# Routing by an inverted permutation: store the tokens unsorted and gather each slot, with turning and scoring inside the products

### What does this kernel compute?

```python
N, D, E, F = 1152, 512, 8, 1024          # second mixture; the first has E = 4

# attention: 2 x 8 heads, 1152 keys, queries pooled in pairs (576 each), head size 64
x = softmax(q_pool @ k.T / 8) @ v        # laid out as (1152, 512)

# first mixture: every token through every expert
p = domain_probs / (domain_probs.sum(-1, keepdims=True) + 1e-09)
x = sum(p[:, e:e + 1] * (np.maximum(x @ w1[e], 0.0) @ w2[e]) for e in range(4))

# second mixture: each token through its best expert
xn = x / (np.linalg.norm(x, axis=-1, keepdims=True) + 1e-06)
en = expert_emb / (np.linalg.norm(expert_emb, axis=-1, keepdims=True) + 1e-06)
logits = xn @ en.T / tau
expert_idx = np.argmax(logits, axis=1)
logits_shift = logits - logits.max(-1, keepdims=True)
probs = np.exp(logits_shift)
probs /= probs.sum(-1, keepdims=True) + 1e-09
gate_w = probs[np.arange(N), expert_idx]
for e in range(E):
    mask = expert_idx == e
    h = np.maximum(x[mask] @ w1[e], 0.0)
    out[mask] = gate_w[mask, None] * (h @ w2[e])
```

### Which lines change?

- The tiles are no longer stored in sorted order. SyncE stores each of the nine tiles in its own order as soon as it is finished (`x_stored`), and the first slot's rows are gathered from there by an index for each row, `source`. Each further slot's rows are gathered in the same way, in place of a plain read. The rows are 512 wide; gate and number are no longer carried in them, and the filler is gone.
- `source` is the inverse of the permutation. VectorE works out each token's rank in its expert, split into a tile number and a spot in the tile, and its slot. GpSimd makes a one-hot matrix of the spots for each token tile (`spots`), VectorE a one-hot of the slots times the token number and times the gate (`vals`), and TensorE multiplies and adds the nine pairs: the result holds, for each spot and slot, the number (plus one) and the gate of the token there. `dest` and `gate` come from it too.
- The prefix sum over token tiles, eight operations of VectorE and two ahead of them, becomes a product with a constant matrix (`preceding`) on TensorE, after one copy of the counts.
- The gate is the reciprocal of the sum of the exponentials, and it is worked out behind the ranks.
- Turning and scoring stand within the products of later tiles (`TURN_AT`); one tile is left to turn behind the last product, instead of three.
- TensorE makes 12 and 14 products of the identity that nobody reads, after the ranks and after the inverse.
- The weights of the second expert to be run are loaded only after the first slot's rows have come (`xr_in`), and VectorE splits half of the first expert's second matrix behind the first slot's rows instead of ahead of them.

```diff
+EARLY_W2 = 2
+TURN_AT = {3: ((4, 0, None),), 4: ((2, 1, 0), (5, 2, 1)), 5: ((2, 3, 2), (5, 4, 3)), 6: ((4, 5, 4),),
+           7: ((4, 6, 5),), 8: ((4, 7, 6),)}
+WARM_RANKED, WARM_GATHERED = 12, 14
...
-ROW = D + 2
+NS = SLOTS + 2
...
-            sp.wait_ge(S["fill_ready"], 1)
-            for t in range(SLOTS + 2):
-                sp.dma_start(rows[t * P:(t + 1) * P, :], filler[:]).then_inc(S["rows_filled"], 16)
...
+            for tt in range(NT):
+                sp.wait_ge(S["l2_free"], L2_BANKS + NT * (E1 - 1) + tt + 1)
+                sp.dma_start(rows[tt * P:(tt + 1) * P, :], acc[:, tt, :]).then_inc(S["x_stored"], 16)
+
+            sp.wait_ge(S["xr_in"], 16)
...
-            def down(e, tt):
...
                 for f in range(FT):
+                    for when, tokens, scored in between:
+                        if f == when:
+                            turn_tokens(tokens)
+                            if scored is not None:
+                                logits(scored)
...
                 for tt in range(TPC, NT):
-                    down(e, tt)
-                    if routing:
-                        turn_tokens(tt - TPC)
-                        if tt > TPC:
-                            logits(tt - TPC - 1)
+                    down(e, tt, TURN_AT[tt] if routing else ())
 
             expert(0, begun=L1_BANKS)
             with pe.Fori(1, E1 - 1) as e:
                 expert(e)
             expert(E1 - 1, routing=True)
-            for tt in range(NT - TPC, NT):
-                turn_tokens(tt)
-                logits(tt - 1)
+            turn_tokens(NT - 1)
+            logits(NT - 2)
             logits(NT - 1)
 
+            def keep_warm(n):
+                for i in range(n):
+                    pe.matmul(L2[2][:, 0:P], ident[:], ident[:], start=True, stop=True)
+
+            pe.wait_ge(S["consts_ready"], 1)
             pe.wait_ge(S["oh_ready"], 1)
+            te = NT * E2
             ohf = onehot[:].rearrange("p t e -> p (t e)")
-            pe.matmul(L1[2][:, 0:NT * E2], tri[:], ohf, start=True, stop=True)
-            pe.matmul(L1[3][:, 0:NT * E2], ones[:], ohf, start=True, stop=True).then_inc(S["rank_ready"], 1)
+            pe.matmul(L1[2][0:te, 0:P], ohf, ones[:], start=True, stop=True).then_inc(S["counts_ready"], 1)
+            pe.matmul(L1[3][:, 0:te], tri[:], ohf, start=True, stop=False)
+            pe.wait_ge(S["counts_copied"], 1)
+            pe.matmul(L1[3][:, 0:te], counts[0:te, :], preceding[0:te, 0:te], start=False, stop=True)
+            pe.matmul(L1[2][:, P:P + E2], counts[0:te, :], preceding[0:te, te:], start=True, stop=True) \
+                .then_inc(S["rank_ready"], 1)
+            keep_warm(WARM_RANKED)
+            pe.wait_ge(S["vals_ready"], 2)
+            for tt in range(NT):
+                pe.wait_ge(S["spots_ready"], tt + 1)
+                last = pe.matmul(L1[0][:, 0:2 * NS], spots[:, tt, :], vals[:, tt].rearrange("p a s -> p (a s)"),
+                                 start=(tt == 0), stop=(tt == NT - 1))
+            last.then_inc(S["inverse_ready"], 1)
+            keep_warm(WARM_GATHERED)
...
             def over_e(v):
                 return v.unsqueeze(2).to_broadcast([P, NT, E2])
 
-            chain(dve.reciprocal(rtau[:], taub[:]))
             dve.wait_ge(S["nx_ready"], 2)
-            chain(dve.tensor_scalar(xnorm[:], xnorm[:], NEPS, None, ALU.add))
+            chain(dve.tensor_scalar(xnorm[:], xnorm[:], NEPS, taub[:, 0:1], ALU.add, ALU.mult))
             chain(dve.reciprocal(rnorm[:], xnorm[:]))
             dve.wait_ge(S["lg_ready"], NT)
             chain(tt_(scaled[:], PM[:, 0:NT * E2].rearrange("p (t e) -> p t e", e=E2), over_e(rnorm[:]), ALU.mult))
-            chain(dve.tensor_scalar(scaled[:], scaled[:], rtau[:, 0:1], None, ALU.mult))
             chain(dve.tensor_reduce(top[:], scaled[:], AX.X, ALU.max))
-            tt_(shifted[:], scaled[:], over_e(top[:]), ALU.subtract).then_inc(S["shift_ready"], 1)
-
             chain(tt_(onehot[:], scaled[:], over_e(top[:]), ALU.is_equal))
             chain(tt_(preferences[:], onehot[:], prefer[:].unsqueeze(1).to_broadcast([P, NT, E2]), ALU.mult))
             chain(dve.tensor_reduce(pick[:], preferences[:], AX.X, ALU.max))
             tt_(onehot[:], preferences[:], over_e(pick[:]), ALU.is_equal).then_inc(S["oh_ready"], 1)
-
-            dve.wait_ge(S["ex_ready"], 1)
-            chain(dve.tensor_reduce(top[:], prob[:], AX.X, ALU.add))
-            chain(dve.tensor_scalar(top[:], top[:], EPS, None, ALU.add))
-            chain(dve.reciprocal(pick[:], top[:]))
-            chain(tt_(prob[:], prob[:], over_e(pick[:]), ALU.mult))
-            chain(dve.tensor_reduce(acc[:, :, D], prob[:], AX.X, ALU.max))
-            chain(dve.tensor_copy(acc[:, :, D + 1], tokno[:]))
+            tt_(shifted[:], scaled[:], over_e(top[:]), ALU.subtract).then_inc(S["shift_ready"], 1)
+
+            te = NT * E2
+            dve.wait_ge(S["counts_ready"], 1)
+            dve.tensor_copy(counts[0:te, :], L1[2][0:te, 0:P]).then_inc(S["counts_copied"], 1)
 
             dve.wait_ge(S["rank_ready"], 1)
-            within = L1[2][:, 0:NT * E2].rearrange("p (t e) -> p t e", e=E2)
-            intile = L1[3][:, 0:NT * E2].rearrange("p (t e) -> p t e", e=E2)
-
-            chain(dve.memset(base[:, :, 0, :], 0.0))
-            chain(dve.tensor_copy(base[:, 0, 1:NT + 1, :], intile))
-            cur, dist = 0, 1
-            while dist < NT:
-                dve.tensor_copy(base[:, 1 - cur, 1:dist + 1, :], base[:, cur, 1:dist + 1, :])
-                chain(tt_(base[:, 1 - cur, dist + 1:, :], base[:, cur, dist + 1:, :],
-                          base[:, cur, 1:NT + 1 - dist, :], ALU.add))
-                cur, dist = 1 - cur, 2 * dist
-            before = base[:, cur]
-
-            chain(tt_(moretiles[:], before[:, NT, :].unsqueeze(2).to_broadcast([P, E2, NT]),
+            dve.wait_ge(S["oh_ready"], 1)
+            chain(tt_(preferences[:], L1[3][:, 0:te].rearrange("p (t e) -> p t e", e=E2), onehot[:], ALU.mult))
+            chain(dve.tensor_reduce(rank[:], preferences[:], AX.X, ALU.add))
+            chain(tt_(above[:], rank[:].unsqueeze(2).to_broadcast([P, NT, NT - 1]),
+                      steps[:, 1:NT].unsqueeze(1).to_broadcast([P, NT, NT - 1]), ALU.is_ge))
+            chain(dve.tensor_reduce(tileno[:], above[:], AX.X, ALU.add))
+            dve.scalar_tensor_tensor(out=spot[:], in0=tileno[:], scalar=-float(P), in1=rank[:],
+                                     op0=ALU.mult, op1=ALU.add).then_inc(S["spot_ready"], 1)
+
+            chain(tt_(moretiles[:], L1[2][:, P:P + E2].unsqueeze(2).to_broadcast([P, E2, NT]),
                       steps[:].unsqueeze(1).to_broadcast([P, E2, NT]), ALU.is_gt))
             chain(dve.tensor_reduce(ntile[:], moretiles[:], AX.X, ALU.add))
             chain(tt_(ntile[:], ntile[:], first1[:], ALU.max))
             chain(tt_(earlier[:], ntile[:].unsqueeze(1).to_broadcast([P, E2, E2]), lessE[:], ALU.mult))
             chain(dve.tensor_reduce(start[:], earlier[:], AX.X, ALU.add))
-
-            chain(tt_(shifted[:], before[:, 0:NT, :], within, ALU.add))
-            chain(dve.scalar_tensor_tensor(out=shifted[:], in0=start[:].unsqueeze(1).to_broadcast([P, NT, E2]),
-                                           scalar=float(P), in1=shifted[:], op0=ALU.mult, op1=ALU.add))
-            chain(tt_(shifted[:], shifted[:], onehot[:], ALU.mult))
-            chain(dve.tensor_reduce(pos[:], shifted[:], AX.X, ALU.add))
-            dve.tensor_copy(posi[:], pos[:]).then_inc(S["pos_ready"], 1)
+            chain(tt_(preferences[:], onehot[:], start[:].unsqueeze(1).to_broadcast([P, NT, E2]), ALU.mult))
+            chain(dve.tensor_reduce(slot[:], preferences[:], AX.X, ALU.add))
+            chain(tt_(slot[:], slot[:], tileno[:], ALU.add))
+            chain(tt_(inslot[:], slot[:].unsqueeze(2).to_broadcast([P, NT, NS]),
+                      slotno[:].unsqueeze(1).to_broadcast([P, NT, NS]), ALU.is_equal))
+            tt_(vals[:, :, 0, :], inslot[:], tokno[:].unsqueeze(2).to_broadcast([P, NT, NS]), ALU.mult) \
+                .then_inc(S["vals_ready"], 1)
+
+            dve.wait_ge(S["ex_ready"], 1)
+            chain(dve.tensor_reduce(expsum[:], prob[:], AX.X, ALU.add))
+            chain(dve.tensor_scalar(expsum[:], expsum[:], EPS, None, ALU.add))
+            chain(dve.reciprocal(gates[:], expsum[:]))
+            tt_(vals[:, :, 1, :], inslot[:], gates[:].unsqueeze(2).to_broadcast([P, NT, NS]), ALU.mult) \
+                .then_inc(S["vals_ready"], 1)
 
             chain(dve.tensor_scalar(active[:], ntile[:], 0.0, None, ALU.is_gt))
             chain(tt_(reached[:], start[:].unsqueeze(1).to_broadcast([P, SLOTS + 1, E2]),
-                      slotno[:].unsqueeze(2).to_broadcast([P, SLOTS + 1, E2]), ALU.is_le))
+                      slotno[:, 0:SLOTS + 1].unsqueeze(2).to_broadcast([P, SLOTS + 1, E2]), ALU.is_le))
```

(110 more changed lines are left out.)

### What did one profiled run look like?

How to read it: one execution, slowest core, us unless ns; L and a number is a source line. 1 busy time by engine, 2 the same in 40 slices (tenths; PEclk the granted TensorE clock), 3 DMA queues, 4 the chain that set the end, 5 groups by cost and what they waited for, 6 DMA issues and landing times.

```text
span 888.3 us, 13132 instructions
## 1 busy us (share of the span) xinstructions
PE 834.4 (94%) x4682; PEld 711.5 (80%) x4683; DVE 398.4 (45%) x644; ACT 311.0 (35%) x509; POOL 240.6 (27%) x220
## 2 busy tenths in 40 slices
PE   6899999999999999999999999999996099999996
PEld 6787878787779898998989998898985078878885
DVE  3576776777665223421314123421414212796235
ACT  2465655556544211220303111220315012775233
POOL 5857877877731000000000000000000400232012
PEclk7999999999999999999999999999998589999999
DMA  7752525243253102200202002200000631586310
GB/s 187 241 137 69 128 71 134 68 114 88 80 173 130 61 1 95 95 1 1 95 0 94 0 0 94 95 1 1 1 1 0 230 114 36 201 320 235 140 43 19
DMA packets 30105, 79.83 MB, mean 90 GB/s; under 512 B 4007, under 2 KB 4007, under 8 KB 30064
## 3 DMA queue, kind: packets, MB, share of 16 engines
q1 hardware_dynamic: 26944, 69.99, 25.6%
q0 software_dynamic: 2960, 8.68, 2.9%
q10 hardware_dynamic: 160, 0.59, 0.3%
HBM read 69.52 MB, written 10.78 MB: 90 GB/s over the span
## 4 chain that ended last, share of the span: by engine, by line
PE 87%; DVE 3%; DMA 3%; issue 2%; POOL 1%; ACT 1%; POOLq 0%; DVEq 0%
PE L L480 23%; PE L L423 22%; PE ring L396 8%; PE scores L362 8%; PE L L595 8%; PE L L569 7%; PE ring L375 6%; DMA xr<-sorted_rows 2%; PE scores L384 1%; POOL sorted_rows L1171 1%; DVE negmax L793 1%; PE L L577 1%; DMA out<-o,destc 1%; ACT a L626 1%; PE L L552 1%
## 5 line engine op out<-in xcount | busy, mean ns | idle before, releaser
L423 PE MATMUL L<-xTh,w1h 128*128 128x384 f32 x384 | 128.5, 335 | 0.0
L423 PE MATMUL L<-xTh,w1l 128*128 128x384 f32 x384 | 128.4, 334 | 0.0
L423 PE MATMUL L<-xTl,w1h 128*128 128x384 f32 x384 | 128.3, 334 | 0.0
L1171 POOL DMA_INDIRECT sorted_rows<-acc,posi x9 | 10.7, 1186 | 414.3 <-DVE posi L984 411.9
L664 ACT ACTIVATE hh<-L 128x384 fp32r<-128x384 f32 x96 | 46.6, 491 | 201.3 <-PE L L423 201.3
L480 PE MATMUL L<-w2h,hh 128*128 128x512 f32 x288 | 114.3, 397 | 0.0
L480 PE MATMUL L<-w2h,hl 128*128 128x512 f32 x288 | 113.8, 395 | 0.0
L480 PE MATMUL L<-w2l,hh 128*128 128x512 f32 x288 | 113.7, 395 | 0.0
L892 DVE SCALAR_TENSOR_TENSOR hl<-L,hh 128x384 fp32r<-128x384 f32 x96 | 52.9, 557 | 123.7 <-ACT hh L664 123.3
L626 ACT ACTIVATE a<-scores,negmax 128x1152 f32<-128x1152 f32 x72 | 87.9, 1221 | 41.0 <-DVE negmax L793 41.0
L793 DVE TENSOR_REDUCE negmax<-scores 128x1 f32<-128x1152 f32 x72 | 97.2, 1350 | 5.0 <-PE scores L362 4.8
(11 more groups left out here) (176 smaller groups left out, 1383.4 us busy)
## 6 DMA issues: line engine op xcount, KB each, us to landing
raw<-in_v SPq DMA_DIRECT2D x48, 512.0 KB, 6.4
raw<-in_w SPq DMA_DIRECT2D x32, 512.0 KB, 5.4
rawK<-in_kT SPq DMA_DIRECT2D x32, 288.0 KB, 4.5
rawQ<-in_qT SPq DMA_DIRECT2D x30, 288.0 KB, 5.8
sorted_rows<-filler SPq DMA_DIRECT2D x19, 257.0 KB, 5.7
V<-in_vr SPq DMA_DIRECT2D x16, 288.0 KB, 3.1
xr<-sorted_rows POOLq DMA_DIRECT2D x15, 257.0 KB
rawQ<-in_qT ACTq DMA_DIRECT2D x2, 288.0 KB, 6.1
```

What stands on the lines that cost most here:

```text
L423: last = pe.matmul(L1[i % L1_BANKS][:, 0:CW], w[:, d, wf], x[:, cols], start=(n == 0), stop=(n == 3 * DT - 1))
```

### How long did it take before?

| | before |
|---|---|
| median of 3 timed runs | 889.45 us (888.01 to 890.19) |
| span of the profiled execution | 888.3 us |
| TensorE matmul busy | 834.4 us, 94% |
| VectorE busy | 398.4 us, 45% |
| ScalarE busy | 311.0 us, 35% |
| GpSimd busy | 240.6 us, 27% |
| TensorE, 655.0 to 673.7 us (last products of the first mixture) | busy 18.70 of 18.70 us, granted clock 1.00 |
| TensorE, 673.7 to 713.0 us (routing) | busy 7.65 of 39.30 us, granted clock 0.59 |
| TensorE, 713.0 to 720.0 us (first slot) | busy 6.34 of 7.00 us, granted clock 0.61 |
| TensorE, 720.0 to 888.0 us (the other slots) | busy 159.22 of 168.00 us, granted clock 0.99 |

### What happened to the run time?

New time over old: 0.9828, so faster.

The changed kernel took 874.29 us in the median of 4 runs (873.55 to 875.87), against 889.42 us for the kernel before (4 runs, 888.01 to 890.19). The ratio is 0.9828, with a 95% interval of 0.9813 to 0.9843. The profiled executions have spans of 874.1 and 888.3 us. They are 14.2 us apart where the medians are 15.1 us apart, since the profiled execution of the changed kernel was the slowest of its four (875.87 us); what follows accounts for the 14.2 us. Issue means here the instruction with which an engine starts a transfer.

The account below looks back on a forecast made before the run. The prediction took TensorE to bound the kernel nearly everywhere except in the routing, where it waits. Its terms summed as 889.45 - 15 (earlier first product) - 2.4 (clock) + 3 (loop) = 875.0 us, range 868 to 881 us.

Parts of the forecast that it names:

- the nine scatters with their landing: Routing, before the first slot's read: removing the scatters, 687.94 to 704.17 us, was to take away 16.2 us.
- this crowding: First slot's read, 6.72 us: it shared the queues with weights, and the change was to remove this.
- the new gather: First slot's rows: issue of 1.0 to 1.9 us after about 0.9 us of starting, landing estimated at 3 us.
- the values for the product (`vals`): Routing, after some 25 small operations at about 0.26 us: `vals` at 688.0 us, the inverse at 690.5 us.
- the forecast 15: First product of the slots: to start near 698.5 us instead of 713.66, 15 us sooner.
- moving turns and scores in among the products: Ahead of the routing, on TensorE: claimed to remove little, 0.5 us, counted within the 15 us.
- The clock in the first slot: First slot's 18 products: unread products keep the clock up, so 4.2 instead of 6.6 us, 2.4 us gained.
- The loop: Slot loop: each read becomes an indirect one on GpSimd behind the output's scatter, 3 us given back.
- The two wrong terms, -2.4 and +3: First slot and loop: 2.4 us gained by the clock kept up, 3 us lost to indirect reads.
- the main term: Routing up to the first product of the slots: 15 us gained by its earlier start.
- its chance of 0.96 for faster: Whole kernel: chance of 0.96 for faster, 0.02 for the same and 0.02 for slower.

### Why was the prediction right in sum, and where three of its terms were not?

**The main cause.** Before, GpSimd scattered nine tiles of tokens into a sorted array, one behind the other, once the row numbers were known, waited until the last had landed, and only then read the first slot back. From the row numbers to that read's issue 17.2 us passed; with a direct gather from unsorted rows, which had been stored while TensorE was still at its products, it is 0.96 us. This is the main cause of the measured outcome. It was tried in the old kernel with eight of the nine scatters left out, so that eight token tiles are missing from the second mixture: the first product of the slots started 16.2 us sooner, 12.4 us of them because the read was issued sooner and 3.8 us because it then ran ahead of the weights, and the kernel took 872.4 instead of 889.7 us. The prediction put the nine scatters with their landing first, at 16.2 us, and had that right: 12.4 us for eight of them, and the 3.84 us that the remaining one with its landing still takes there. That the first product, too, moved by 16.2 us in this run is chance, since 3.8 us of that are the crowding.

**The crowded read.** The old read of the first slot's rows took 6.72 us beside the next expert's weights. With those held back in the old kernel it took 2.95 us, and the kernel 885.66 us instead of 889.66. The prediction named this crowding, though it let both share the queues: the profile has the weights in one queue and the read in another, and what they share are the DMA engines, busy for 0.96 of the time and moving 384 GB/s from 705 to 710 us. It put the new gather at 1.0 to 1.9 us of issue and 3 us of landing; it took 4.27 us, 1.94 for the issue and 2.33 behind it. The wait for the first rows, which the change puts ahead of the loading of weights, was hardly needed for that: in the changed kernel the first load came 10.6 us after that wait was over, and counted from the table of the slots, ready at 692.6 us, the same 10.6 us would put it at 703.2 us (an estimate), while the rows were there at 697.96. The Trainium skill (DMA: Bandwidth & Descriptors, section Anatomy of one DMA — SWDGE (gpsimd) path) gives for a transfer from GpSimd's queue 2.0 us plus its bytes over 436 GB/s, an estimate of 2.6 us for these 256 KB; the undisturbed plain read of 2.95 us agrees nearly, the gather with its longer issue lies above.

**The longer chain of small operations.** Inverting the permutation costs 4.06 us more than working out row numbers did. The prediction had the values for the product (`vals`) at 688.0 us and the inverse at 690.5 us; the values came at 688.8 (numbers) and 689.94 (gates), the product was done at 692.2, and the indices (`source`) stood at 692.7 us. Of this, 0.56 us had been lost before the third expert, by chance, and 1.1 us went to turning and scoring, where a gain of 0.5 was forecast. Two engines then end close together. GpSimd needed 5.42 us for the nine one-hot matrices, up to 691.73 us, and TensorE's product waits for them. But VectorE works through the table of the slots between the values and `source`, up to 692.6 us, without a pause, and the chain that ended last runs through it: the table, placed ahead of `source`, held the gather back by some 0.3 us more than the product did, and quicker one-hot matrices alone could have bought nothing. So the first product came 13.4 us sooner by the clock of the profile, not the forecast 15.

**Turning inside the products: the sign was wrong.** The prediction took moving turns and scores in among the products for 0.5 us gained. TensorE does the same turns and scores, so the last product merely ends later, here at 677.6 instead of 673.1 us. Before, turns and scores of earlier tiles had filled the time in which VectorE made the last sum; now TensorE waits 0.84 us for that sum and has nothing else to do. The stretch grew by 1.11 us. With the old places put back into the changed kernel it shrank by 1.28 us, but nothing was left of that in the total (875.38 against 874.62 us), and where it went is open.

**The clock in the first slot: the gain did not come.** The prediction expected 2.4 us, because unread products would keep TensorE's clock up, and the 18 products of the first slot took 6.71 us, as long as before. The unread products end at about 695.4 us, and the rows come at 697.96. TensorE stood idle in between and again for 1.6 us behind the turning; the granted clock was still 1.00 up to 698.0 us, then fell, and was 0.50, that is 1.2 GHz, from 700.3 to 705.0 us. So the step that failed is the overlap: the unread products end before the gather has landed, and nothing keeps TensorE at work behind the turning. When both gaps were filled with more unread products, but for 0.49 us, the clock stood at 1.00 from 694.2 us on and the 18 products took 4.46 us. This agrees with the Trainium skill (TensorE: Matmul & The Clock Gate, section HAM oscillation), which says that a wait for a transfer between matmuls can bring the clock down for the work behind it. Yet only 1.3 us were left of the gain in the time (873.34 against 874.62 us, intervals that overlap): the clock fell in the midst of the added products, and they held TensorE until 697.97 us, so that the first product came 1.00 us later. What the unread products do earn, some 2 us, lies ahead of the first slot's products: without them the nine inverse products took 4.06 instead of 2.20 us, the turning of the first rows 1.11 instead of 0.71, and the first product of the slots came 2.05 us later.

**The loop: the loss did not come either.** The prediction charged 3 us for indirect reads in the loop, since an indirect store there had taken 3.43 us to issue while weights were split. The gathers in that stretch took 1.20, 1.99 and 1.65 us, TensorE waited 0.6 us for rows in it (1.2 before), and the slots behind the first took 151.53 us against 151.83. Of the four stores in that stretch three took 3.42 us and one 1.14 us, where all four had taken 3.43 us before. VectorE was splitting weights during all of these, the short store included, so that splitting beside it does not by itself make an issue long (the issue of each of the four stores began 0.96 or 0.97 us after a series of three splits had begun), and the duration of the stores was no measure for the gathers. The step that failed is this cost, carried over from stores to gathers; why the durations differ was not tried and stays open.

**The sum.** The two wrong terms, -2.4 and +3, nearly cancelled, and the forecast of 875.0 us fell 0.7 us from 874.29. The closeness is luck: the main term was sound, but the stretch to the first product gave 1.6 us less than forecast (0.56 us of that by chance), the clock 2.5 us less and the loop 3.3 us more. The gain of 1.7% is clear of its interval. It is less than 2%, as was the gain in the prediction's own sum (1.6%); its chance of 0.96 for faster fits that sum only if every gain clear of noise counts as faster.

### What carries over to other kernels?

When rows have to be sorted between two stages, try storing them unsorted as soon as they are made and gathering by the inverse permutation: here nine scatters one behind the other, 16.2 us behind the decision, became one gather, for 4.1 us more of small operations. If unread products are to hold the clock, see in the trace where they end and where the next real product begins: here the clock stayed up across a pause of 0.7 us, and not across the 4.9 us from the last unread product to the first of the slots. And moving an engine's own work ahead of its last product gained nothing here, because that work had covered the time of another engine's last sum.

### What did the runs show of the hardware beyond that?

- The granted clock can fall while TensorE is busy throughout: in the kernel with 25 unread products behind the inverse it was 1.00 from 688.5 to 690.0 us, in the inverse's own products, 0.50 from 690.7 to 693.7 us, in the unread ones, and 1.00 again from 694.2 us. TensorE had paused for 0.49 us before 688.49 us and was busy for all of the time from there to 697.9 us. With 14 in their place, in the changed kernel, the clock stayed at 1.00 from 689.0 to 697.9 us, pauses of 0.71 and 2.56 us included.
- Where within the first slot the clock rises differs between executions: the same 18 products took 6.71 and 6.01 us in two profiles of one kernel, and 7.20, 6.69, 5.96 and 5.74 us in others where TensorE had waited ahead of them.
- From the first rows (697.96 us) to SyncE's first load of weights (708.59 us) 10.6 us pass, with no transfer in between; in the old kernel with the weights held back it was 10.6 us too (706.99 to 717.60 us). In the code only register reads for the first slots of its loop stand there; what each of them takes was not measured. The loads so start late in any case, and the wait for the first rows that the change adds moves them further.
- An indirect store's issue took 3.42 us in three of four cases beside the splitting of weights, and 1.14 us in the fourth, in the changed kernel; a gather's took 1.20 to 1.99 us in the same stretch, and most of both took 1.0 us elsewhere in the loop.
